# Eight slot lengths instead of four for the expert products of a two-layer mixture of experts

### What is the reference?

```python
def _moe_ref(x, expert_emb, tau, w1, w2):
    xn = x / (np.linalg.norm(x, axis=-1, keepdims=True) + 1e-06)
    en = expert_emb / (np.linalg.norm(expert_emb, axis=-1, keepdims=True) + 1e-06)
    logits = xn @ en.T / tau
    expert_idx = np.argmax(logits, axis=1)
    ...
    for e in range(E):
        mask = expert_idx == e
        h = np.maximum(x[mask] @ w1[e], 0.0)
        out[mask] = gate_w[mask, None] * (h @ w2[e])

def _moe2_ref(x, w_skip, w_gate, w1, w2):
    do_compute = x @ w_skip > 0
    out = x.copy()
    xc = x[do_compute]
    e_idx = np.argmax(xc @ w_gate, axis=1)
    ...
    for e in range(E):
        mask = e_idx == e
        h = np.maximum(xc[mask] @ w1[e], 0.0)
        y[mask] = gate_w[mask, None] * (h @ w2[e])
    out[do_compute] = xc + y
```

### What was edited?

A slot gets one of eight levels, found by comparing its count with seven bounds. The level's upper half is the old class, now with lengths `levels[1::2]`, (352, 384, 424, 512) and (128, 256, 320, 512), by which ScalarE, VectorE, the transposes and the first layer's results go. The lower bit goes to a second packed word, `fine`, which TensorE alone reads to choose among eight lengths for the first layer's up and down products and the second layer's up products; second-layer up products are never under 256 columns. The first layer's last down products and its results, formerly in one branch, are in two. In the second layer a slot of class 0 has one token tile.

```diff
-    SIZES = ((320, 384, 448, 512), (256, 320, 384, 512))
+    LEVELS = ((320, 352, 368, 384, 400, 424, 448, 512), (64, 128, 192, 256, 272, 320, 384, 512))
+    SIZES = tuple(levels[1::2] for levels in LEVELS)
+    NL = len(LEVELS[0]) - 1
+    LEAST = (256, 256)
...
+            for m in range(2):
+                for i in range(NL):
+                    d.memset(bound[:, m, i:i + 1], float(LEVELS[m][i]))
...
-                link(d.tensor_scalar(low[:, :], cnt[:, :], float(SIZES[m][0] - 63), 0.0, ALU.subtract, ALU.max))
-                link(d.tensor_scalar(s_vi[:, :], low[:, :], 255.0, None, ALU.min))
-                link(d.tensor_single_scalar(tab[:, VAR:VAR + N1], s_vi[:, :], 6, ALU.logical_shift_right))
-                link(d.tensor_tensor(var_w[:, :], tab[:, VAR:VAR + 14], pw[:, :], ALU.mult))
-                link(d.reduce_sum(code_f[:, :], var_w[:, :].rearrange("p (k s) -> p k s", s=7), AX.X))
-                d.tensor_copy(tab[:, CODE:CODE + 2], code_f[:, :])
+                link(d.tensor_tensor(gl, bc(cnt[:, :], nl, 2), bc(bound[:, m, :], nl, 1), ALU.is_gt))
+                link(d.reduce_sum(level[:, :], gl, AX.X))
+                link(d.tensor_copy(s_vi[:, :], level[:, :]))
+                link(d.tensor_single_scalar(tab[:, VAR:VAR + N1], s_vi[:, :], 1, ALU.logical_shift_right))
+                d.tensor_tensor(var_w[:, :], tab[:, VAR:VAR + 14], pw[:, :], ALU.mult)
+                link(d.scalar_tensor_tensor(out=fine[:, :], in0=tab[:, VAR:VAR + N1], scalar=-2.0, in1=level[:, :], op0=ALU.mult, op1=ALU.add))
+                link(d.tensor_tensor(fin_w[:, :], fine[:, 0:14], pw[:, :], ALU.mult))
+                d.reduce_sum(code_f[:, 0:2], var_w[:, :].rearrange("p (k s) -> p k s", s=7), AX.X)
+                link(d.reduce_sum(code_f[:, 2:4], fin_w[:, :].rearrange("p (k s) -> p k s", s=7), AX.X))
+                d.tensor_copy(tab[:, CODE:CODE + 4], code_f[:, :])
...
-                        dve.wait_ge(s_gb, s + 1)
-                        outputs_b(s, par, 0, P, False)
+                        with dve.If(((code >> (s * 2)) & 3) > 0):
+                            dve.wait_ge(s_gb, s + 1)
+                            outputs_b(s, par, 0, P, False)
+                        with dve.If(((code >> (s * 2)) & 3) == 0):
+                            dve.wait_ge(s_gb, s + 1)
+                            outputs_b(s, par, 0, P, True)
...
+                def by_level(s, part):
+
+                    def one(i):
+                        lengths = [max(LEAST[m], n) for n in LEVELS[m][2 * i:2 * i + 2]]
+                        if lengths[0] == lengths[1]:
+                            part(lengths[0])
+                            return
+                        for j, n in enumerate(lengths):
+                            with pe.If(((fine >> (s * 2)) & 3) == j):
+                                part(n)
+
+                    for i in range(4):
+                        with pe.If(((code >> (s * 2)) & 3) == i):
+                            one(i)
...
-                    by_length(s, lambda n: up(s, n))
+                    by_level(s, lambda n: up(s, n))
                     if m == 0:
                         with pe.If(s > 0):
                             rank_next(s - 1)
-                        by_length(s, lambda n: down_a(s, n, (0,)))
+                        by_level(s, lambda n: down_a(s, n, (0,)))
                     else:
-                        down_b(s, 0, P, False)
+                        with pe.If(((code >> (s * 2)) & 3) > 0):
+                            down_b(s, 0, P, False)
+                        with pe.If(((code >> (s * 2)) & 3) == 0):
+                            down_b(s, 0, P, True)
                     with pe.If(used > s + 1):
                         rows_in(s + 1, 1 - par)
                     if m == 0:
-                        def rest(n):
-                            down_a(s, n, (1, 2))
-                            results(s, n)
+                        by_level(s, lambda n: down_a(s, n, (1, 2)))
+                        by_length(s, lambda n: results(s, n))
                     else:
                         def rest(n):
                             for j, w in tiles(n)[1:]:
                                 down_b(s, j, w, j == tiles(n)[-1][0])
-                    by_length(s, rest)
+                        by_length(s, rest)
```

More of the change, by code:

```diff
@@ L130, in build @@
         var_w = const("var_w", [P, 14])
-        code_f = const("code_f", [P, 2])
+        fin_w = const("fin_w", [P, 14])
+        code_f = const("code_f", [P, 4])
+        bound = const("bound", [P, 2, NL])
         N1 = NS + 4
         VAR, RUN, BASE, END, USED, CODE = 0, N1, 2 * N1, 3 * N1, 3 * N1 + E, 3 * N1 + E + 1
-        tab_of = [const(f"tab{m}", [P, CODE + 2], I32) for m in range(2)]
+        tab_of = [const(f"tab{m}", [P, CODE + 4], I32) for m in range(2)]
         ok_of = [const(f"ok{m}", [P, TJ + N1 * TJ]) for m in range(2)]
@@ L143, in build @@
         s_gd = const("s_gd", [P, N1 * E])
-        s_t = {n: const(n, [P, N1]) for n in ("s_ex", "s_base", "s_tot", "s_n", "s_cnt", "s_low")}
+        s_t = {n: const(n, [P, N1]) for n in ("s_ex", "s_base", "s_tot", "s_n", "s_cnt", "s_level", "s_fine")}
+        s_gl = const("s_gl", [P, N1 * NL])
         s_vi = const("s_vi", [P, N1], I32)
@@ L1280, in _ @@
                 by4 = lambda x: x[:, :].rearrange("p (s j) -> p s j", j=TJ)
-                ex, base, tot, n_of, cnt, low = (s_t[n] for n in ("s_ex", "s_base", "s_tot", "s_n", "s_cnt", "s_low"))
+                ex, base, tot, n_of, cnt, level, fine = (s_t[n] for n in ("s_ex", "s_base", "s_tot", "s_n", "s_cnt", "s_level", "s_fine"))
+                nl = [P, N1, NL]
+                gl = s_gl[:, :].rearrange("p (s l) -> p s l", l=NL)
                 dve.wait_ge(s_count, m + 1)
@@ L1857, in _ @@
                 code = pe.snap(pe.value_load(tab[0:1, CODE:CODE + 1], min_val=0, max_val=16383) + (pe.value_load(tab[0:1, CODE + 1:CODE + 2], min_val=0, max_val=16383) << 14))
+                fine = pe.snap(pe.value_load(tab[0:1, CODE + 2:CODE + 3], min_val=0, max_val=16383) + (pe.value_load(tab[0:1, CODE + 3:CODE + 4], min_val=0, max_val=16383) << 14))
                 rows_in(0, 0)
```

### Where does the old version spend its time?

The page is one execution under the profiler, slowest core; times in us unless marked ns, Lnnn a source line. Parts: engine busy times, 40 slices in busy tenths (PEclk is TensorE's granted clock), DMA queues, the critical chain, the costliest instruction groups (busy, mean ns, idle before and its releaser), DMA issues.

```text
span 820.0 us, 15879 instructions
## 1 busy us (share of the span) xinstructions
PE 672.2 (82%) x4786; PEld 611.7 (75%) x4786; DVE 483.6 (59%) x1165; ACT 405.2 (49%) x747; POOL 280.5 (34%) x315
## 2 busy tenths in 40 slices
PE   0678878989989990789999998989950889999893
PEld 0476766878878880778998898978940879899883
DVE  5565576768685655345584674745624556677570
ACT  6664677676775430343473553634520544455350
POOL 4303122231413143221445425422235244255421
PEclk9889799999999996699999999999975889999997
DMA  7431443425232603150533524324302235555520
GB/s 266 120 117 40 118 155 102 122 70 139 80 80 78 197 32 107 44 186 29 184 106 134 163 72 179 120 103 155 105 30 95 91 115 172 170 200 185 190 89 20
DMA packets 68454, 97.60 MB, mean 119 GB/s; under 512 B 28067, under 2 KB 51117, under 8 KB 68397
## 3 DMA queue, kind: packets, MB, share of 16 engines
q1 hardware_dynamic: 57900, 82.03, 31.1%
q0 software_dynamic: 10496, 14.84, 5.6%
HBM read 86.79 MB, written 21.04 MB: 132 GB/s over the span
## 4 chain that ended last, share of the span: by engine, by line
PE 66%; ACT 9%; DVE 9%; issue 8%; DMA 3%; another core or an unknown queue 2%; POOL 1%; POOLq 0%; SPq 0%; DVEq 0%; ACTq 0%
PE bank L1763 8%; PE bank L1765 8%; PE bank L1764 7%; PE bank L1780 4%; PE bank L1781 4%; PE bank L1782 4%; PE bank L1608 3%; PE bank L1594 3%; PE bank L1796 3%; PE bank L1798 3%; PE bank L1797 3%; PE bank L1625 2%; PE bank L1810 2%; PE bank L1555 2%
## 5 line engine op out<-in xcount | busy, mean ns | idle before, releaser
L1763 PE MATMUL bank<-xh,w1h 128*128 128x256 f32 (+3 forms) x384 | 127.2, 331 | 17.2 <-issue 11.5
L925 ACT ACTIVATE hh<-bank 128x256 fp32r<-128x256 f32 (+3 forms) x128 | 57.8, 451 | 152.5 <-PE bank L1765 141.8
L1764 PE MATMUL bank<-xh,w1l 128*128 128x256 f32 (+3 forms) x384 | 124.9, 325 | 0.0
L1765 PE MATMUL bank<-xl,w1h 128*128 128x256 f32 (+3 forms) x384 | 124.8, 325 | 0.0
L1346 DVE SCALAR_TENSOR_TENSOR hl<-bank,hh 128x256 fp32r<-128x256 f32 (+3 forms) x128 | 64.9, 507 | 80.9 <-ACT hh L925 60.1
L607 POOL DMA_INDIRECT out<-yg,idx_o x64 | 68.8, 1076 | 95.3 <-DVE yg L1407 52.3
L1763 PEld LDWEIGHTS bank<-xh,w1h 128*128 128x128 f32 x384 | 76.2, 198 | 22.9 <-issue 21.5
L1764 PEld LDWEIGHTS bank<-xh,w1l 128*128 128x128 f32 x384 | 76.1, 198 | 1.0
L1765 PEld LDWEIGHTS bank<-xl,w1h 128*128 128x128 f32 x384 | 75.9, 198 | 1.1
L1780 PE MATMUL bank<-hh,w2h 128*128 128x384 f32 (+1 forms) x192 | 68.3, 356 | 5.3 <-issue 3.8
L1181 DVE TENSOR_TENSOR w2l<-raw,w2h 128x384 fp32r<-128x384 f32 x128 | 70.8, 553 | 0.0
(11 more groups left out here) (227 smaller groups left out, 1647.0 us busy)
## 6 DMA issues: line engine op xcount, KB each, us to landing
raw<-in_moe_w SPq DMA_DIRECT2D x32, 1536.0 KB, 7.5
a_t<-in_a SPq DMA_DIRECT2D x24, 384.0 KB, 3.8
qk_t<-in_qk SPq DMA_DIRECT2D x24, 384.0 KB, 3.4
x_a<-ysb SPq DMA_DIRECT2D x24, 196.0 KB, 1.9
vt<-in_v SPq DMA_DIRECT2D x24, 192.0 KB, 3.3
list<-nobody SPq DMA_DIRECT2D x2, 1536.0 KB, 8.9
out<-yg,idx_o POOLq DMA_INDIRECT x64
xg<-x_a,idx_g POOLq DMA_INDIRECT x32
```

The costliest lines, as they stand in the source:

```text
L925: a_.activation(hh[:, f, 0:n], U[f % 3][:, 0:n], ACT.Relu).then_inc(s_hh[m], 1)
L1763: t.matmul(U[f % 3][:, 0:n], wh, xh[:, k_, 0:n], start=k_ == 0, stop=False)
L1764: t.matmul(U[f % 3][:, 0:n], wl, xh[:, k_, 0:n], start=False, stop=False)
L1765: i = t.matmul(U[f % 3][:, 0:n], wh, xl[:, k_, 0:n], start=False, stop=k_ == KC - 1)
```

### What were the times without the change?

| what | value |
|---|---|
| time, median of 3 runs | 828.63 us (822.76 to 832.37) |
| the profiled execution, its own time | 821.62 us |
| its span | 820.0 us |
| TensorE busy | 672.2 us (82%) |
| VectorE, ScalarE, GpSimd busy | 59%, 49%, 34% |
| chain that ended last | TensorE 66%, ScalarE 9%, VectorE 9%, issue 8%, DMA 3% |
| first layer's slots by length | five at 384, three at 448 |
| second layer's slots by length | seven at 256, one at 320 |

### What did the forecast say?

TensorE was taken to set the pace in both expert layers, busy 82% of the span with 66% of the chain of waits. 828.6 - 6.7 - 0.7 - 0.7 + 1.0 gave about 821.5 us, range 813 to 829.

### What happened to the run time?

The kernel now needs 22.1% more time.

The changed kernel takes 1009.15 us (median of 10 runs, 1005.18 to 1016.2) against 827.37 us before (also the median of 10): 1.2207 times the time, 95% interval 1.2159 to 1.2256. 813 to 829 us was forecast.

What follows compares the result with a forecast made beforehand.

Steps and rivals of the forecast that it cites:

- the nested tests and the extra dispatch: TensorE's added tests and the separate dispatch of the first layer's results: perhaps 1 us more in all.
- way to a slower kernel: 32 added or deepened TensorE dispatches not hidden, 1.06 us each: 34 us more, about 854 us; slower given 0.09.
- Columns: First layer's up and down products: 112 of 192 padding columns go, 0.060 us a column a slot, 6.7 us less.
- the mechanism: Second layer: skipped token tile, about 4.2 us of TensorE, becomes a wait for VectorE's low parts of w1, except in last slot.
- the small gain: Second layer: 0.7 us for the skipped tile, 0.7 us for up products at 272 columns (1.5 us at about even odds).
- the 4.2 us of the tile: Second layer: TensorE time of the 24 products that a slot of up to 128 tokens loses, about 4.2 us.

### Why was the prediction wrong?

The table puts the runs side by side. "Issue waits" is the sum of TensorE's waits put down to issue in the first layer; instructions and branches are counted in the compiled code of that layer. The last four rows are runs with the four old lengths of the first layer and all else as changed.

| kernel | instructions | branches | packets, first layer | issue waits, us | first layer, us | time, us |
|---|---|---|---|---|---|---|
| before | 1767 | 34 | 7 | 10.3 | 274.6 | 827.37 |
| changed | 3071 | 62 | 104 | 142.2 | 446.9 | 1009.15 |
| four old lengths, nothing added | 1771 | 38 | 7 | 8.9 | 275.3 | 829.56 |
| with 54 products that never run | 1879 | 38 | 72 | 66.8 | 352.8 | 913.43 |
| with 24 more branches, empty | 1831 | 62 | 72 | 88.3 | 384.3 | 942.14 |
| with these branches, without the code for 320 columns | 1521 | 62 | 6 | 13.7 | 279.9 | 833.59 |

The Trainium skill, in "Runtime: NRT & Kernel Launch", section "Instruction fetch mechanics", says that TensorE holds 128 KiB of instructions, 2048 of them, refilled in blocks of 16 KiB (256 instructions), and that a taken branch to a target outside the current window of two blocks waits for a fetch. The packets of 16.4 KB and the waits at the jumps agree; a window of only two blocks does not, since the kernel before ran seven passes without a packet. By that block, an estimate, the section is 6.9 blocks long before, 7.2 with the added branches, 7.3 with the products that never run and 12.0 in the changed kernel. The 72 packets of the second and the third are 9 a pass, the 104 of the changed kernel 13. The loss set in earlier than at 2048 instructions, between 1771 and 1831. Since the loop need not begin at a block's edge, a section of about seven blocks can touch nine; that this is the reason was not tried.

**The size of the loss.** In the first layer 131.4 us of the 172.3 are time without a matmul, and the other 40.9 are slower matmuls: after each long wait the first products ran at about half the speed (0.32 us from one to the next at 384 columns, 0.17 us in the steady stretch), and the granted clock of the layer, a mean over both, was 0.80 instead of 0.97. The two distances go with the clock's two levels, 1.2 and 2.4 GHz. So each long wait is paid once in itself and again in the products after it.

**The step that failed.** The prediction said that the nested tests and the extra dispatch "cost perhaps 1 us". It priced a new branch by what is executed in it and took code that is jumped over as free. Its way to a slower kernel, 32 dispatches at 1.06 us each, about 854 us, had the same fault: it counted dispatches, at the price of a gap in a kernel whose code stays. The tests themselves were cheap: with the 62 branches and little code the kernel took 1.0109 times the time before, with 38 branches 1.0039 times, which is about 6 us. The length of the loop's code was the term that was left out, and it was worth some 180 us.

**Columns: right.** Padding to be dropped was put at 112 columns and 6.7 us. The slots ran at 368, 384 (four), 400 (two) and 424 columns, 3128 in all, so 136 columns went. With exactly these four lengths, and so no product code added, the first layer took 265.9 us against 275.3 with the four old ones, 9.4 us less, or 0.069 us a column for the forecast 0.060. The granted clock was 0.98 against 0.96, so a part of the 9.4 us may be the clock's. The kernel as a whole was not clear of the noise even then: 0.9956 times the time before, interval 0.99 to 1.0011.

**Second layer: the mechanism right, the small gain not there.** The prediction said that a slot of up to 128 tokens would turn its skipped tile into a wait for the low parts of the next w1. One slot has so few, the second one. With the four old first-layer lengths and the second layer as changed, the wait after it can be read from the timeline (start us, us, instruction, idle before):

```profile
683.63 1.78 PE L1785 MATMUL bank<-ident,xg 128*128 128x128 f32 x9 [0.88 <-issue]
690.80 0.59 PE L1797 MATMUL bank<-xh,w1h 128*128 128x272 f32 x1 [5.40 <-issue]
```

From the transposes to the first up product pass 7.17 us, where the kernel before took 6.45 us between the same two slots; 5.40 us of it are idle. The chain of waits shows VectorE's low part of w1 in that gap until 689.20 us and 1.60 us of issue behind it. So the 4.2 us of the tile came back as idle time. The changed kernel shows the same wait, 5.39 us. The slot after it did run at 272 columns instead of 320, but behind the idle stretch the granted clock was 0.84 against 1.00 before, and the slot took 15.7 us instead of 15.0 from its first up product to the next transposes.

A cost that was not forecast: the first tile's products of a second-layer slot now stand in two branches, and behind them the next slot's transposes begin late. TensorE's waits put to issue before these transposes are 3.4 us in the second layer of the changed kernel, four times up to 1.2 us; the kernel before has none there. The part behind the first layer's last result became 6.9 us longer in all, so the second layer lost time, where 1.4 us of gain was forecast. That the split branch makes these waits was not tried.

### What carries over to other kernels?

Code in a loop has a price even where no pass executes it: before adding variants of an unrolled body inside a loop, count the instructions from the loop's top to its end, and look at the instruction packets of the loop's stretch in the profile, which must not grow with the passes. Specialise by adding as few bodies as the data needs: four lengths that fit these slots gave the gain in columns here, 9.4 us in the first layer, and eight lost 180 us. Such a fit holds for these inputs alone: a slot of more than 424 tokens would have been cut. Long "issue" waits at the turn of a loop together with more instruction packets are the sign of it.

### What did the runs show of the hardware that was not expected?

- The edge is sharp: with 1771 instructions in the first layer's section on TensorE there were 7 packets in all; with 1831 there were 72, 9 a pass, and the kernel took 112.6 us more. In this kernel the old version stood 4 instructions under the highest count that was seen to be good.
- A packet of 16.4 KB cost between 0.9 and 1.4 us of TensorE's waiting: 57.9 us of added issue waits for 65 added packets with the products that never run, 131.9 us for 97 in the changed kernel. With the same 72 packets, the code that never runs, at one place, left 66.8 us of issue waits and the branches all over the loop 88.3 us, so where the jumps land counts as well; how was not tried.
- In the profiled executions the part from the last result of the first layer to the end was 222.2 us in the changed kernel and 221.8 with four old lengths, against 215.3 before. Ahead of the first layer another 7.5 us lie between the changed kernel and the one before (337.9 and 330.4 us to the first transpose), nearly all in the attention part, whose products the change leaves alone; in the other runs, with the same code there, this start lay between 331.7 and 340.8 us. The cause was not looked for. The longer table shows little: TensorE waited 18.8 us for the first gather instead of 18.4.
